# Routing operands in PSUM, the low half of the hidden values on VectorE, and a row list per expert

### Which function is being tuned?

```python
def _moe2_ref(x, w_gate, w1, w2):
    N, D = x.shape                     # 3072, 384
    E = w_gate.shape[1]                # 8
    cap = N // E                       # 384
    flat = (x @ w_gate).flatten()
    order = np.argsort(-flat)
    ...
    for idx in order:
        tok, e = (int(idx) // E, int(idx) % E)
        if assigned[tok] >= 0 or counts[e] >= cap:
            continue
        assigned[tok] = e
        counts[e] += 1
    ...
    for e in range(E):
        mask = assigned == e
        h = np.maximum(x[mask] @ w1[e], 0.0)      # w1: 384 x 1024
        out[mask] = h @ w2[e]                     # w2: 1024 x 384
```

### Which lines change?

- In the routing instructions of VectorE that read two operands, one of the two is now held in PSUM (banks 7 and 3): the candidates, the codes, the sums, a copy of the taken flags, and constants. The block of a position is found by two comparisons of 24 elements each in place of the ge array of 96, and the one-hot rows are written by two long instructions in place of 24 short ones.
- h_lo of the eight slots is computed by VectorE (low_part) straight from the PSUM result and h_hi. ScalarE's copy hf and GpSimd's subtraction are gone. TensorE's waits for m_full become waits for m_lo.
- idx holds the rows of each expert, so that the copy idx_o and its waits are gone.
- ScalarE and GpSimd split weights four parts ahead in place of three. GpSimd issues the next gather after the first two of a slot's remaining low weights, and the loops over slots of VectorE and GpSimd are unrolled. All low weights, the last expert's too, are made by GpSimd.
- The searches and the products are interleaved anew: the placing of a slot stands ahead of the next search, and the products of slot 0 begin after three of the six steps of search 1.

```diff
-                    eng.activation(h_hi[:, f % SLOTS, 0:CAP], ps[:, 4 + f % SLOTS, 0:CAP], ACT.Relu)
-                    eng.activation(hf[:, f % SLOTS, :], ps[:, 4 + f % SLOTS, 0:CAP], ACT.Relu).then_inc(m_full, 1)
-                    if f + 3 < FT:
-                        weights(s, f + 3)
+                    eng.activation(h_hi[:, f % SLOTS, 0:CAP], ps[:, 4 + f % SLOTS, 0:CAP], ACT.Relu).then_inc(m_full, 1)
+                    if f + LOOK < FT:
+                        weights(s, f + LOOK)
...
             def slot(s):     # GpSimd
-                    eng.tensor_tensor(h_lo[:, f % SLOTS, 0:CAP], hf[:, f % SLOTS, :], h_hi[:, f % SLOTS, 0:CAP].bitcast(fp32),
-                                      ALU.subtract).then_inc(m_lo, 1)
...
+                if s > 0:
+                    scatter(s - 1, 2 * s)
+                weights(s, LOOK)
+                weights(s, LOOK + 1)
+                if s + 1 < E2:
+                    gather(s + 1, [(p_tk, 2 * s + 1)])
+                for f in range(LOOK + 2, FT):
+                    weights(s, f)
+                if s + 1 < E2:
+                    for f in range(LOOK):
+                        weights(s + 1, f)
+                    for c in range(KC):
+                        rows(s + 1, c)
...
+            def low_part(s, f):     # VectorE
+
+                eng.wait_ge(m_full, s * FT + (SLOTS + f + 1))
+                eng.scalar_tensor_tensor(out=h_lo[:, f % SLOTS, 0:CAP], in0=ps[:, 4 + f % SLOTS, 0:CAP], scalar=0.0,
+                                         in1=h_hi[:, f % SLOTS, 0:CAP].bitcast(fp32), op0=ALU.max, op1=ALU.subtract).then_inc(m_lo, 1)
...
             def place(s):
-                step(eng.tensor_tensor(ge[:], pos[:].unsqueeze(1).to_broadcast([P, QB + 1, TILES]),
-                                       bounds[:].unsqueeze(2).to_broadcast([P, QB + 1, TILES]), ALU.is_ge))
-                eng.tensor_tensor(part[:], ge[:, 0:QB, :], ge[:, 1:QB + 1, :], ALU.subtract)
...
+                eng.tensor_scalar(far, pos[:], 512.0, None, ALU.add)
+                step(eng.tensor_scalar(past, pos[:], float(P - 512), None, ALU.is_ge))
+                step(eng.scalar_tensor_tensor(out=blk[:], in0=pos[:], scalar=float(2 * P - 512), in1=past, op0=ALU.is_ge, op1=ALU.add))
+                step(eng.scalar_tensor_tensor(out=low, in0=blk[:], scalar=-float(P), in1=far, op0=ALU.mult, op1=ALU.add))
+                for a in range(QB):
+                    eng.scalar_tensor_tensor(out=rhs[:, :, a, :], in0=blk[:].unsqueeze(2).to_broadcast([P, TILES, 2]), scalar=float(a),
+                                             in1=jp.rearrange("p (j z) -> p j z", z=2), op0=ALU.is_equal, op1=ALU.mult)
...
             def spots(first, end):
-                for j in range(first, end):
-                    o = eng.tensor_scalar(onehot[:, j, :], iota_b, low[:, 1, j:j + 1], None, ALU.is_equal)
+                here = slice(first, end)
+                o = eng.tensor_tensor(onehot[:, here, :], low[:, here].unsqueeze(2).to_broadcast([P, end - first, P]),
+                                      iota_b.unsqueeze(1).to_broadcast([P, end - first, P]), ALU.is_equal)
...
+            def around(s):     # VectorE, slots 2 to 5
+
+                place(s)
+                spots(0, 18)
+                low_part(s - 1, 0)
+                spots(18, TILES)
+                low_part(s - 1, 1)
+                find(s + 1, 0)
+                low_part(s - 1, 2)
+                judge(s + 1, 0)
+                number(s)
+                find(s + 1, 1)
+                low_part(s - 1, 3)
+                judge(s + 1, 1)
...
+                find(s + 1, 5)
+                low_part(s - 1, 5)
+                judge(s + 1, 5)
+                close(s + 1)
+                low_part(s - 1, 6)
...
+            def around(s):     # TensorE
+
+                products(s - 1, 0, 10)
+                numbers(s)
+                at_part = 10
                 for t in range(STEPS):
-                    in_count, in_flags = BESIDE_SEARCH[t]
-                    products(s - 1, upto, upto + in_count)
+                    in_count, in_flags = STEADY[t]
+                    products(s - 1, at_part, at_part + in_count)
                     counts(s + 1, t)
-                    products(s - 1, upto + in_count, upto + in_count + in_flags)
+                    products(s - 1, at_part + in_count, at_part + in_count + in_flags)
                     narrowed(s + 1, t)
```

More of the change, by code:

```diff
@@ L31 @@
 NEXT = 32
+LOOK = 4
 def layered_mixture_kernel(nc, rk_t, rkv_tok, w_t, u_rows, probs, experts, w_gate, w_gate_rows, const_f, const_b, x2_rows, out):
@@ L121, in layered_mixture_kernel @@
         pos = new("pos", [P, TILES])
[L122 to L125, removed]
+        blk = new("blk", [P, TILES])
         rhs = new("rhs", [P, TILES, QB, 2], bf16)
-        idx = new("idx", [P, QB], i32)
-        idx_o = new("idx_o", [P, QB], i32)
+        idx = new("idx", [P, E2, QB], i32)
         zero_t = new("zero_t", [P, 1])
-        zero_i = new("zero_i", [P, 1], i32)
         tick = new("tick", [P, 1])
@@ L172, in layered_mixture_kernel, with beside @@
         xf = at("xf", [P, KC, CAP], fp32, x_at + 8 * QB * DM)
-        hf = at("hf", [P, SLOTS, CAP], fp32, x_at + 8 * QB * DM + 4 * KC * CAP)
         onehot = at("onehot", [P, TILES, P], bf16, x_at + 8 * QB * DM + 4 * (KC + SLOTS) * CAP)
         ps = ctx.enter_context(nc.psum_tensor("ps", [P, 8, 512], fp32))
+        def beside(bank, at_col, *shape):
+            n = 1
+            for x in shape:
+                n *= x
+            return ps[:, bank, at_col:at_col + n]
+        narrow, passes = beside(7, 0, 64), beside(7, 64, E2)
+        prio_p, ones_p = beside(7, 72, E2), beside(7, 80, TILES)
+        first_c = beside(7, 104, 2, 64).rearrange("p (i c) -> p i c", i=2)
+        row, raw, code, mine = beside(7, 232, E2), beside(7, 240, TILES), beside(7, 264, TILES), beside(7, 288, TILES)
+        tied, taken_p, total = beside(7, 312, TILES), beside(7, 336, TILES), beside(7, 360, TILES)
+        lower_key = beside(7, 384, TILES)
+        past, far, low = beside(3, 80, TILES), beside(3, 104, TILES), beside(3, 128, TILES)
+        jp = beside(3, 160, 2 * TILES)
         c_w = sem("c_w")
@@ L245, in layered_mixture_kernel @@
         p_tk = sem("p_tk")
-        r_cp = sem("r_cp")
         o_out = sem("o_out")
@@ L415, in _ @@
             eng.wait_ge(x2_out, 16 * NTB)
-            for f in range(3):
+            for f in range(LOOK):
                 weights(0, f)
@@ L526, in slot @@
             def slot(s):
[L528 to L535, removed]
-                    eng.tensor_tensor(h_lo[:, f % SLOTS, 0:CAP], hf[:, f % SLOTS, :], h_hi[:, f % SLOTS, 0:CAP].bitcast(fp32),
-                                      ALU.subtract).then_inc(m_lo, 1)
[L538 to L544, removed]
+                if s > 0:
[7 more added lines that the diff above has]
+                if s + 1 < E2:
+                    for f in range(LOOK):
+                        weights(s + 1, f)
                     for c in range(KC):
                         rows(s + 1, c)
-                    scatter(s, 2 * s + 2)
-            eng.sem_inc(m_lo, SLOTS)
             eng.wait_ge(x2_out, 16 * NTB)
-            for f in range(3):
+            for f in range(LOOK):
                 weights(0, f)
@@ L555, in _ @@
                 rows(0, c)
-            slot(0)
-            with eng.Fori(1, E2 - 2) as s:
+            for s in range(E2):
                 slot(s)
-            slot(E2 - 2)
-            slot(E2 - 1)
             scatter(E2 - 1, 2 * E2 - 1)
@@ L581, in _ @@
             eng.memset(zero_t[:], 0.0)
-            eng.memset(zero_i[:], 0)
             eng.memset(cum[:], 0.0)
+            eng.sem_inc(m_lo, SLOTS)
             step(eng.memset(left[:], float(sum(range(E2)))))
@@ L682, in _ @@
             eng.tensor_scalar(digits[:], iota_b[:, 0:64], 1 / P, None, ALU.mult)
+            eng.tensor_copy(prio_p, prio)
+            eng.tensor_copy(ones_p, ones_f[:])
             for i in range(2):
@@ L686, in _ @@
             eng.memset(minus[:], -1 / P)
[L687 to L690, removed]
+            step(eng.memset(taken_p, 0.0))
+            step(eng.memset(taken[:], 0.0))
             def low_parts(n, between=None):
@@ L803, in number @@
                 eng.wait_ge(r_ip, s + 1)
-                if not isinstance(s, int) or s > 0:
-                    eng.wait_ge(g_in, s * (16 * QB))
-                    eng.wait_ge(r_cp, s)
                 with nc.allow_low_precision(reason="sums of two small whole numbers"):
[L809 to L827, removed]
-                    eng.tensor_scalar(okays[0:k, :], ps[0:k, 3, 0:E2], CAP - 0.5, None, ALU.is_ge, ALU.max,
-                                      accum_out=passed[0:k, t:t + 1]).then_inc(r_fl, 1)
-                    if placed is not None:
-                        if t == 0:
-                            place(placed)
-                            spots(0, 8)
-                        if t == 2:
```

(238 more changed lines are left out.)

66 lines of the change are left out of this document (27 added, 39 removed).

### What did one profiled run look like?

The page is one execution under the profiler, slowest core; times in us unless marked ns, Lnnn a source line. Parts: engine busy times, 40 slices in busy tenths (PEclk is TensorE's granted clock), DMA queues, the critical chain, the costliest instruction groups (busy, mean ns, idle before and its releaser), DMA issues.

```text
span 1427.9 us, 21801 instructions
## 1 busy us (share of the span) xinstructions
PE 1256.5 (88%) x7790; PEld 1129.0 (79%) x7790; DVE 622.7 (44%) x1472; ACT 322.0 (23%) x675; POOL 466.1 (33%) x380
## 2 busy tenths in 40 slices
PE   3667789999999999999999999999459789788886
PEld 2566669999999999999999999999448678677776
DVE  6666652222222222222222256667686665664321
ACT  2434421111111111111111111111022234133352
POOL 4656581000330000700002500000055676568673
PEclk9888899999999999999999999999657888879798
DMA  6676751000110000200000100000132232233220
GB/s 247 186 213 187 202 139 34 0 0 0 36 53 0 0 0 0 77 11 0 0 0 0 44 22 22 22 22 22 60 124 73 77 116 77 72 94 103 85 91 27
DMA packets 35441, 90.63 MB, mean 63 GB/s; under 512 B 4944, under 2 KB 14544, under 8 KB 35280
## 3 DMA queue, kind: packets, MB, share of 16 engines
q1 hardware_dynamic: 31184, 77.62, 17.9%
q0 software_dynamic: 3072, 9.44, 2.0%
q10 hardware_dynamic: 1152, 3.15, 0.6%
HBM read 71.31 MB, written 9.44 MB: 57 GB/s over the span
## 4 chain that ended last, share of the span: by engine, by line
PE 69%; DVE 8%; POOL 6%; issue 3%; ACT 1%; DMA 0%; POOLq 0%; ACTq 0%; DVEq 0%
PE ps L961 22%; PE ps L963 21%; PE ps L962 21%; PE ps L1027 2%; DVE ge L787 2%; DVE onehot L797 2%; POOL out L508 2%; DVE at_least L823 1%; POOL w_lo L513 1%; POOL h_lo L536 1%; POOL xs L524 1%; DVE low L791 1%; POOL xg L519 1%; PE ps L1042 1%; PE ps L919 0%
## 5 line engine op out<-in xcount | busy, mean ns | idle before, releaser
L961 PE MATMUL ps<-w_hi,h_hi 128*128 128x384 f32 x960 | 335.3, 349 | 10.3 <-POOL h_lo L536 10.3
L695 DVE SCALAR_TENSOR_TENSOR h_lo<-ps,h_hi 128x512 fp32r<-128x512 f32 x192 | 132.7, 691 | 474.8 <-ACT h_hi L374 474.6
L963 PE MATMUL ps<-w_hi,h_lo 128*128 128x384 f32 x960 | 330.0, 344 | 0.0
L962 PE MATMUL ps<-w_lo,h_hi 128*128 128x384 f32 x960 | 329.2, 343 | 0.0
L961 PE MATMUL ps<-xs,w_hi 128*128 (+1 forms) x768 | 303.0, 395 | 5.3 <-POOL xs L524 2.1
L963 PE MATMUL ps<-xs,w_lo 128*128 (+1 forms) x768 | 298.0, 388 | 0.0
L962 PE MATMUL ps<-xs,w_hi 128*128 (+1 forms) x768 | 297.8, 388 | 0.0
L374 ACT ACTIVATE h_hi<-ps 128x512 fp32r<-128x512 f32 x192 | 115.2, 600 | 685.3 <-PE ps L963 685.3
L431 POOL TENSOR_TENSOR w_hi<-w_raw,zero_t 128x768 fp32r<-128x768 f32 x32 | 46.9, 1467 | 504.9 <-PE ps L963 504.9
L961 PEld LDWEIGHTS ps<-w_hi,h_hi 128*128 128x128 f32 x960 | 185.6, 193 | 19.4 <-POOL h_lo L536 12.6
L962 PEld LDWEIGHTS ps<-w_lo,h_hi 128*128 128x128 f32 x960 | 186.0, 194 | 6.2
(11 more groups left out here) (155 smaller groups left out, 1188.9 us busy)
## 6 DMA issues: line engine op xcount, KB each, us to landing
w_raw<-experts SPq DMA_DIRECT2D x88, 384.0 KB, 3.0
rkv<-rkv_tok SPq DMA_DIRECT2D x24, 576.0 KB, 4.8
rk<-rk_t SPq DMA_DIRECT2D x24, 512.0 KB, 4.1
xs<-y_parts SPq DMA_DIRECT2D x48, 144.0 KB, 3.5
x_rows<-x_tok SPq DMA_DIRECT2D x6, 768.0 KB, 3.5
w_raw<-experts ACTq DMA_DIRECT2D x8, 384.0 KB, 8.9
xs<-y_parts SPq DMA_DIRECT2D x16, 96.0 KB, 2.5
wg_b<-w_gate_rows SPq DMA_DIRECT2D x1, 1536.0 KB, 6.2
```

Of the source, the lines that this page charges most:

```text
L695: eng.scalar_tensor_tensor(out=h_lo[:, f % SLOTS, :], in0=ps[:, 4 + f % SLOTS, :], scalar=0.0, in1=h_hi[:, f % SLOTS, :].bitcast(fp32), op ...
L961: eng.matmul(out, a_hi, b_hi_, start=first, stop=False)
L962: eng.matmul(out, a_hi, b_lo_, start=False, stop=False)
L963: return eng.matmul(out, a_lo, b_hi_, start=False, stop=last)
```

### How fast was the old version?

| what | value |
|---|---|
| time, median of 3 | 1440.43 us (1439.92 to 1451.99) |
| the profiled execution's own time | 1429.68 us |
| its span | 1427.9 us |
| TensorE busy | 1256.5 us, 88% |
| VectorE busy | 622.7 us, 44% |
| ScalarE busy | 322.0 us, 23% |
| GpSimd busy | 466.1 us, 33% |

### Did it help?

Run time went down by 4.7%.

The changed kernel takes 1376.03 us (median of 4, 1372.95 to 1378.35) against 1440.9 us for the kernel before in the same comparison. The ratio is 0.9532, with a 95% interval of 0.9482 to 0.9582: 65 us less. The profiled execution of the changed kernel took 1372.95 us, and its span is 56.9 us shorter than that of before.

What follows compares the result with a forecast made beforehand. No engine is full; a ring hand-over bounds a slot, TensorE waiting for GpSimd's h_lo and VectorE's comparisons. Steady slots 36 us, slot before the last two 12, slot 0 4, last two 5, start 6: 63 off 1440, 1377 us (1355 to 1402).

Steps and rivals of the forecast that it cites:

- The total: Whole kernel: 63 us off 1440, so 1377 us, range 1355 to 1402; chance of faster 0.93.
- The reading of the ge row: VectorE's ge instruction: 6.2 us for 96 elements against 0.54 for 372 with a PSUM operand; looks blocked by GpSimd.
- The steady slot, 49 to 40 us, four times 9: Steady loop: each slot falls from 49 to about 40 us, 9 us in four slots, 36 us.
- Its first part, 5 + 2 us off the VectorE chain: Steady slot, routing chain: about 5 us from replacing ge, some 2 us more in other two-operand instructions.
- Its second part, 2 to 3 us from an earlier h_lo: Steady slot: 2 to 3 us from earlier h_lo and a denser TensorE.
- Slot 0 and the start, 4 + 6 us: Slot 0 gives about 4 us; three second-search steps no longer ahead of the first product give 6 us.
- The last three slots, 12 + 5 us: The slot before the last two gives about 12 us, the last two, without routing, together 5 us.
- The way to the other side: h_lo in VectorE's one order: TensorE waits, slots some 3 us longer, kernel about 1465 us; chance of slower 0.03.

### Why was the prediction right, and which of its terms were not?

**The main cause.** The changed kernel takes 1376 us in place of 1441, and the largest part of this is that the routing instructions of VectorE hardly wait for GpSimd any more. With all of the change but the operands, which were put back in SBUF, the kernel took 1407.75 us, so the place of the operands is worth 32 of the 65 us. Where h_lo is made by GpSimd in both kernels, it is worth 48.5 (1380.23 against 1428.76 us). With neither part, the new order and the rest of the change took 15 us off (1443.8 to 1428.76 us). That the operands cost time by waiting for GpSimd was shown by cutting GpSimd's low weights from 768 columns to 8, which leaves the rest of them out: then operands in PSUM and in SBUF lay 4 us apart (1366.11 and 1370.25 us) in place of 32. The Trainium skill has this rule, on the page "SBUF — State Buffer", section "Who interferes with whom": a VectorE instruction with two SBUF inputs contends with a GpSimd instruction that reads SBUF, the second to issue is fully blocked, and one with at most one SBUF input (outside the two-port modes) does not contend. For two SBUF inputs against one, the traces agree: the same comparison of 24 elements, begun while GpSimd ran a 1.85 us subtraction, took 1.84 us with both inputs in SBUF and 0.24 us with one in PSUM. Two instructions with a single SBUF input waited all the same (last section); whether they ran in such a mode, no trace shows.

**The total: right.** 1377 was forecast and 1376.03 measured, inside 1355 to 1402. That it came out this close is luck: terms of the sum were off in both directions, the start, slot 0 and the steady slots came to 21 us less than forecast, the last three slots to 14.5 us more. These shares come from the two profiled executions, which lie 56.9 us apart and not 65: the one of the kernel before took 1429.68 us, less than any of the times that its median was taken from (1439.92 us and up).

**The reading of the ge row: right.** The prediction took 6.2 us for 96 elements, beside 0.54 us for 372 with an operand in PSUM, as a sign that GpSimd blocks it. In the trace of before one such instruction lasts 7.67 us and ends 0.13 us behind GpSimd's last of six back-to-back instructions; undisturbed it took 0.26. But putting small instructions in its place does not give back the time by itself. With the small instructions, all operands in SBUF and h_lo on GpSimd, slots 2 and 3 took 49.3 and 50.7 us, where they took 49.8 and 49.1 before. The wait stood at other instructions there: a sum of 24 elements (total) took up to 1.69 us in place of 0.18.

**The steady slot, 49 to 40 us, four times 9: too large.** Slots 2 and 3 fell by 8.2 and 7.4 us, to 41.7. Slot 1 gained only 2.0: TensorE waits 3.1 us at its start for VectorE's running sum of slot 2 (cum), and its first 5 us run at a granted clock of 0.50, the lower of the two levels of TensorE's clock. Slot 4 gained 4.6: it runs the same 347 TensorE instructions as slot 3, but at a lower granted clock. The two windows, slot 3 and slot 4 of the changed kernel:

```profile
core 0: us, PE busy (x) PEld busy (x) DVE busy (x) ACT busy (x) POOL busy (x), PEclk, DMA share, GB/s
1194.77:1236.49 41.72, 38.63 (x347) 34.21 (x346) 23.86 (x73) 13.45 (x26) 23.63 (x19) 0.92 0.32 104
1236.49:1281.66 45.17, 43.35 (x347) 38.32 (x346) 20.90 (x61) 13.34 (x26) 23.65 (x20) 0.77 0.29 96
```

In all this term brought 22 us, not 36. Its first part, 5 + 2 us off the VectorE chain, was about right: putting the operands back alone cost 5.7 us in such a slot, and 8.5 and 10.0 us where GpSimd made h_lo. Its second part, 2 to 3 us from an earlier h_lo, is the step that failed. With h_lo put back on GpSimd and the operands left in PSUM, these slots took 40.7 us, not more than the 41.7 of the full change. Only with the operands in SBUF was the move worth 2.0 and 3.2 us there, and this by less waiting of VectorE. The trace of before had said so. What TensorE waited for from 1100 to 1400 us (us in total, times, longest):

```profile
PE ps L1027 <- DVE at_least L823: 24.3, 4, 7.5
PE ps L1066 <- DVE onehot L797: 12.4, 2, 8.5
PE ps L961 <- POOL h_lo L536: 10.3, 7, 3.0
```

The 12.4 us for the one-hot rows belong to slot 5, and 5.2 of the 10.3 us for h_lo to slots 5 to 7. In slots 1 to 4 TensorE waited 24.3 us for VectorE's comparisons and 5.1 us for h_lo.

**Slot 0 and the start, 4 + 6 us: the start held, slot 0 failed.** The first product begins 8.2 us earlier (6 were forecast), but slot 0 then takes 57.0 us in place of 51.9. Together 3.1 us, not 10. Three search steps moved into the slot, and the change made a new wait, which I had not looked for. Lines of the changed kernel in order of time:

```profile
1077.15 0.20 POOL L503 TENSOR_TENSOR tick<-zero_t 128x1 f32<-128x1 f32 x1 [15.71 <-issue]
...
1081.27 8.90 POOL L514 TENSOR_TENSOR w_lo<-w_raw,w_hi 128x768 fp32r<-128x768 f32 x5
...
1083.15 0.69 PE L1046 MATMUL ps<-xs,w_hi 128*128 128x384 f32 x1 [6.41 <-POOL w_lo L514]
```

GpSimd now issues the gather of slot 1 ahead of the last two low weights of slot 0. It stood idle for 15.7 us until the row numbers of slot 1 were there (VectorE writes idx at 1076.87), and TensorE then waited 6.4 us for a low weight that GpSimd could have made long before: ScalarE had written its high part by 1062.5. In the steady slots TensorE has no such wait. The kernel with h_lo on GpSimd and the operands in PSUM has the gather of slot 1 behind all low weights of slot 0: TensorE waited for no low weight there, and slot 0 took 52.6 us in place of 57.0. Since that kernel differs in h_lo too, what the order alone is worth is not shown; it was not tried by itself.

**The last three slots, 12 + 5 us: too small, 31.5 us.** The prediction gave 12 us to slot 5 and 5 us to the last two, which hold no routing. But before, slot 5 still placed the last two experts. One 24-element instruction of that placing lasted 8.99 us, and TensorE waited 8.5 us for the one-hot rows behind it. Here the parts of the change weigh differently. The three slots took 111.3 us before and 95.0 with the new order and the rest alone. With the operands in PSUM besides they took 93.3, with h_lo on VectorE in place of that 89.0, and with both 79.8. So here h_lo on VectorE pays, 13.5 us where the operands lie in PSUM, while in the steady slots it does not. Of the 13.5 us, 7.1 are TensorE's waits for GpSimd's h_lo, and 2.2 more its wait for a sum of VectorE that GpSimd had held up for longer (2.9 us in place of 0.7).

**The way to the other side.** The prediction feared that TensorE would wait for h_lo in VectorE's one queue. From 1100 us on only the transposes of the changed kernel waited for it, 3.7 us in three waits. With GpSimd's subtraction kept and the rest changed, the products waited 12.7 us for h_lo.

What stays open: the two runs with h_lo on VectorE or on GpSimd, with PSUM operands, are 4 us apart with overlapping intervals, so that the move helps the total there is not shown by the times, only that it shortens the last slots in the profiles; they differ in the place of the gather as well. The 15 us of order, placing, row list and earlier gather were not taken apart. Why the clock stays low for longer in slot 4 is not settled: in both slots TensorE waits once for a judged step (1.87 us in slot 3, 1.82 us in slot 4) and is busy for 3.1 and 3.2 us of the 5 us around that wait; behind it the clock is 0.58 for 5 us and then 1.00 in slot 3, and 0.50 for 15 us in slot 4.

### What carries over to other kernels?

When a short VectorE instruction shows a mean far above its shortest, look at what GpSimd runs beside it before touching either: the waiting is counted as VectorE's busy time, and where both inputs lie in SBUF one of them can be moved to PSUM; here this cost nothing of its own (245 ns in place of 249). Moving operands to PSUM paid most where GpSimd had most to do: 48.5 us with h_lo on GpSimd, 32 without. Price the phases of a kernel one by one: with the operands in PSUM, moving h_lo was worth nothing in the slots with a search and 13.5 us in those without.

### What did the runs show of the hardware that was not expected?

A VectorE instruction that waits for GpSimd can be held through several GpSimd instructions, not only through the one that runs when it starts. The 7.67 us of ge go across six of them, and this instruction of 24 elements, in the kernel before, across six subtractions, an index copy and the end of a scatter's issue:

```profile
1310.03 8.99 DVE L791 SCALAR_TENSOR_TENSOR low<-low,pos 128x24 f32<-128x24 f32 x1
1310.61 1.01 POOL L536 TENSOR_TENSOR h_lo<-hf,h_hi 128x384 fp32r<-128x384 f32 x1
1311.57 1.84 POOL L513 TENSOR_TENSOR w_lo<-w_raw,w_hi 128x768 fp32r<-128x768 f32 x1
...
1317.19 1.79 POOL L513 TENSOR_TENSOR w_lo<-w_raw,w_hi 128x768 fp32r<-128x768 f32 x1
```

It ends at 1319.02, and the last w_lo at 1318.98. But this is no rule. In the same kernel other instructions with two SBUF inputs were let in after one GpSimd instruction, although the next followed at once:

```profile
1202.67 1.96 POOL L513 TENSOR_TENSOR w_lo<-w_raw,w_hi 128x768 fp32r<-128x768 f32 x1
1202.97 1.71 DVE L854 TENSOR_TENSOR best<-best,taken 128x24 f32<-128x24 f32 x1
1204.60 2.96 POOL L524 TENSOR_TENSOR xs<-xf,xs 128x384 fp32r<-128x384 f32 x3
```

Here the wait ends at 1204.68, 0.05 us behind w_lo, while GpSimd works on until 1207.56. What decides between the two cases is not shown. So one such instruction cost between the rest of one GpSimd instruction (1.5 us here) and the rest of a whole run of them (8.8 us above).

An instruction that reads one tensor from SBUF and writes to SBUF can wait as well. own_t<-taken (24 elements, a comparison with a constant) took 0.17 us in the changed kernel with the low weights cut short. In the changed kernel itself it ended 0.05 us behind two low weights, and with h_lo on GpSimd 0.04 us behind five subtractions (groups of 1100 to 1300 us, first the changed kernel, then the other):

```profile
L964 DVE TENSOR_SCALAR own_t<-taken 128x24 bf16<-128x24 f32 x1 | 2.8, 2796 | 0.0
```

```profile
L966 DVE TENSOR_SCALAR own_t<-taken 128x24 bf16<-128x24 f32 x1 | 5.7, 5726 | 0.0
```

The wait goes the other way too. With the operands in SBUF and low weights of 8 columns, one such subtraction of GpSimd lasted 1.65 us and ended 0.06 us behind a VectorE instruction of 1.74 us with two SBUF inputs (onehot). With the operands in PSUM none lasted over 0.22 us.
